# Opening of a fused mLSTM and mixture-of-experts kernel: where the first gate columns are made, and in which order the first units are loaded

## The edit

Four moves in the opening. (1) The transpose of the first columns is split: the bias columns are transposed after 60 of the 150 products of ones, and ScalarE copies them between the second and the third sigmoid piece. (2) The exponentials of the weight row and of the carry, the transpose of all 80 rows, the 24 products of ones and the 12 carry products go from before the first unit's scores and decays to behind them. (3) The loads of unit 0 wait until the last piece of `o_tok` has landed, those of units 1 and 2 until unit 0 has landed. (4) VectorE's rows for the later chunks and its copy of `c_all` go behind the first probabilities, `gate_shares` behind the first `combine`, and GpSimd's first `mask` ahead of its first `weigh_v`.

```diff
@@ -77,7 +77,7 @@
     NOWHERE = 100000.0
     NEG = -1.0e30
 
-    GATE_COLS, GATE_G, GATE_C, GATE_BIAS = 11, 17, 18, 21
+    GATE_BIAS0, GATE_COLS, GATE_G, GATE_C, GATE_BIAS = 10, 11, 17, 18, 21
 
     CONST_ONES, CONST_IDENT, CONST_SPREAD, CONST_SET, CONSTS = 1, 5, 7, 9, 12
     EMPTY = BATCHES
@@ -98,6 +98,7 @@
     DOT_TILES = 2
     PE_TILES = [NT * c + DOT_TILES for c in range(BLOCKS1 - 1)] + list(range(TILES - NT, TILES))
 
+    WARM_FIRST = 60
     WARM_SHORT, WARM_COLS, WARM_GAP, WARM_LONG = 150, 24, 6, 50
 
 
@@ -276,6 +277,8 @@
         sig_done = sem("sig_done")
         cols_pe = sem("cols_pe")
         carry_pe = sem("carry_pe")
+        bias0_pe = sem("bias0_pe")
+        bias0_done = sem("bias0_done")
         bias_pe = sem("bias_pe")
         cols_done = sem("cols_done")
         carry_done = sem("carry_done")
@@ -366,8 +369,10 @@
             sp.wait_ge(mask_rows, BATCHES)
             sp.wait_ge(g_lo_done, 1)
             load_g(0, 0)
+            sp.wait_ge(o_in[O_PIECES - 1], 16)
             load_unit(0, 0)
             load_g(0, 1)
+            sp.wait_ge(unit_in[0], UNIT_LOADS)
             load_unit(0, 1)
             load_unit(0, 2)
             sp.wait_ge(g_lo_done, 2)
@@ -432,9 +437,16 @@
                 for _ in range(products):
                     pe.matmul(ps_before[:, 0:right.shape[1]], left, right, start=True, stop=True)
 
+            def first_bias():
+
+                pe.wait_ge(pool_const, CONST_IDENT)
+                pe.wait_ge(gate_step, GATE_BIAS0)
+                pe.transpose(ps_upd[:, 0:BH], rows3[0:BH, 0:P], ident[0:BH, 0:BH]).then_inc(bias0_pe, 1)
+
             def first_columns():
 
                 pe.wait_ge(gate_exp, 1)
+                pe.wait_ge(bias0_done, 1)
                 pe.transpose(ps_upd[:, 0:80], rows3[:, 0:P], ident[0:80, 0:80]).then_inc(cols_pe, 1)
 
             def carry_columns():
@@ -508,6 +520,10 @@
                     other_columns()
                 if not last:
                     spread_g(i, r + 1, 0)
+                if opening == 0:
+                    keep_warm(WARM_COLS, ones[:], ones[:])
+                    first_columns()
+                    carry_columns()
                 if opening == 1:
                     pe.wait_ge(state_done, 1)
                 if opening is None:
@@ -553,13 +569,12 @@
 
 
             pe.wait_ge(pool_const, CONST_ONES)
-            keep_warm(WARM_SHORT, ones[:], ones[:])
+            keep_warm(WARM_FIRST, ones[:], ones[:])
+            first_bias()
+            keep_warm(WARM_SHORT - WARM_FIRST, ones[:], ones[:])
             pe.wait_ge(pool_const, CONST_SPREAD)
             spread_g(0, 0, 0)
             spread_g(0, 0, 1)
-            keep_warm(WARM_COLS, ones[:], ones[:])
-            first_columns()
-            carry_columns()
             scores(0, 0)
             attend(0, 0, opening=0)
             attend(0, 1, opening=1)
@@ -805,16 +820,13 @@
             act.wait_ge(mask_rows, 1)
             act.activation(g_rows[1][:], g_rows[0][:].bitcast(F32), ACT.Copy).then_inc(mask_rows, 1)
             for piece in range(O_PIECES):
+                if piece == O_PIECES // 2:
+                    act.wait_ge(bias0_pe, 1)
+                    act.activation(cols3[:, 0, 0:BH], ps_upd[:, 0:BH], ACT.Copy).then_inc(bias0_done, 1)
                 act.wait_ge(o_in[piece], 16)
                 s = sig[:, piece * UNITS // O_PIECES:(piece + 1) * UNITS // O_PIECES, :]
                 act.activation(s, s, ACT.Sigmoid).then_inc(sig_done, 1)
-            act.wait_ge(gate_step, GATE_COLS)
-            act.activation(rows3[32:48, 0:P], warg[:, 0:P], ACT.Exp).then_inc(gate_exp, 1)
-            act.wait_ge(gate_step, GATE_C)
-            act.activation(c_scale[:], c_arg[:], ACT.Exp).then_inc(carry_exp, 1)
-            act.wait_ge(cols_pe, 1)
-            act.activation(cols3[:, 0, :], ps_upd[:, 0:80], ACT.Copy).then_inc(cols_done, 1)
-            act.wait_ge(cols_done, 1)
+            act.wait_ge(bias0_done, 1)
 
             def decays(i, r, halves=range(2)):
 
@@ -842,6 +854,12 @@
                                ACT.Copy).then_inc(xt_hi_done, 1)
 
             decays(0, 0)
+            act.wait_ge(gate_step, GATE_COLS)
+            act.activation(rows3[32:48, 0:P], warg[:, 0:P], ACT.Exp).then_inc(gate_exp, 1)
+            act.wait_ge(gate_step, GATE_C)
+            act.activation(c_scale[:], c_arg[:], ACT.Exp).then_inc(carry_exp, 1)
+            act.wait_ge(cols_pe, 1)
+            act.activation(cols3[:, 0, 32:80], ps_upd[:, 32:80], ACT.Copy).then_inc(cols_done, 1)
             decays(0, 1)
             act.wait_ge(bias_pe, 1)
             act.activation(cols3[:, 1:, 0:BH], ps_t[:, BH:CHUNKS * BH].rearrange("p (c g) -> p c g", g=BH),
@@ -1050,9 +1068,9 @@
             pool.wait_ge(gate_step, GATE_G)
             pool.tensor_tensor(later_chunks, g_sum[:, later].rearrange("h (c t) -> h c t", t=P),
                                d_start[:, 1:].unsqueeze(2).broadcast_to([BH, CHUNKS - 1, P]), ALU.add)
+            mask(0)
             pool.wait_ge(cols_done, 1)
             weigh_v(0)
-            mask(0)
             weigh_v(1)
             mask(1)
             pool.wait_ge(gate_step, GATE_BIAS)
@@ -1294,11 +1312,6 @@
 
             g_parts(later)
             dve.wait_ge(pool_const, CONSTS)
-            chain(dve.tensor_tensor(rows3[0:BH, later], gate_i[:, later], m_run[:, P + 1:S + 1], ALU.subtract))
-            bias_rows(later)
-            assert done[0] == GATE_BIAS
-            dve.wait_ge(carry_pe, 1)
-            dve.tensor_copy(c_all[:].rearrange("p n c -> p (n c)"), ps_first[0:GR, 0:BATCHES * 3 * CHUNKS]).then_inc(carry_done, 1)
             def gate_shares():
 
                 dve.wait_ge(small_in, 32)
@@ -1312,8 +1325,13 @@
                 dve.wait_ge(y_free, NT)
 
             probabilities(0, 0)
+            chain(dve.tensor_tensor(rows3[0:BH, later], gate_i[:, later], m_run[:, P + 1:S + 1], ALU.subtract))
+            bias_rows(later)
+            assert done[0] == GATE_BIAS
+            dve.wait_ge(carry_pe, 1)
+            dve.tensor_copy(c_all[:].rearrange("p n c -> p (n c)"), ps_first[0:GR, 0:BATCHES * 3 * CHUNKS]).then_inc(carry_done, 1)
+            combine(0, 0)
             gate_shares()
-            combine(0, 0)
             probabilities(0, 1)
             combine(0, 1)
             dve.wait_ge(cols_pe, 2)
```

## The computation

```python
# stage 1: recurrence per (batch, head), 768 steps
m_new  = maximum(f[t] + m, i[t])
f_stab = exp(f[t] + m - m_new);  i_stab = exp(i[t] - m_new)
C = f_stab * C + i_stab * outer(v[t], k[t])
n = f_stab * n + i_stab * k[t]
y[t] = sigmoid(o[t]) * (C @ q[t]) / maximum(abs(n @ q[t]), 1)
# stage 2: dense mixture, 4 experts, x is [1536, 320], w1 [320,1024], w2 [1024,320]
out += p[:, e] * (relu(x @ w1[e]) @ w2[e])
# stage 3: top-1 routed mixture, 8 experts of capacity 384
out[i] = gate[i] * (relu(x[i] @ w1[expert[i]]) @ w2[expert[i]])
```

## Baseline

| what | value |
|---|---|
| runs, us | 596.64, 596.65, 607.35 |
| median, us | 596.65 |
| profiled execution, span, us | 609.6 |
| PE, PEld busy | 98%, 96% |
| DVE, ACT, POOL busy | 50%, 35%, 33% |
| mean granted TensorE clock, profiled execution | 0.964 |
| PE share of the chain that ended last | 87% |

### One profiled run, no edit

The page is one execution under the profiler, slowest core; times in us unless marked ns, Lnnn a source line. Parts: engine busy times, 40 slices in busy tenths (PEclk is TensorE's granted clock), DMA queues, the critical chain, the costliest instruction groups (busy, mean ns, idle before and its releaser), DMA issues.

```text
span 609.6 us, 10939 instructions
## 1 busy us (share of the span) xinstructions
PE 596.7 (98%) x4081; PEld 587.4 (96%) x4081; DVE 306.2 (50%) x700; ACT 215.0 (35%) x469; POOL 199.4 (33%) x221
## 2 busy tenths in 40 slices
PE   9999999999999999999999999999999998999996
PEld 9999998999999999999999999999989998899996
DVE  8455876223323322332332335876644498965472
ACT  6424575213312311321331231231305385646341
POOL 4243648111101101101110110242241567775461
PEclk9657999999999999999999999999989998999999
DMA  8743653981011011101101100111124657664400
GB/s 234 182 127 110 183 206 122 360 331 48 0 47 48 4 43 47 47 1 47 47 0 47 47 13 37 48 52 75 48 73 136 227 161 247 230 235 161 144 16 16
DMA packets 21699, 64.78 MB, mean 106 GB/s; under 512 B 3354, under 2 KB 11267, under 8 KB 21536
## 3 DMA queue, kind: packets, MB, share of 16 engines
q1 hardware_dynamic: 19744, 60.24, 30.9%
q0 software_dynamic: 1920, 4.07, 1.8%
HBM read 53.42 MB, written 13.01 MB: 109 GB/s over the span
## 4 chain that ended last, share of the span: by engine, by line
PE 87%; ACT 3%; DVE 3%; DMA 2%; issue 2%; POOL 1%; SPq 0%; POOLq 0%; DVEq 0%; ACTq 0%
PE bank L583 27%; PE bank L598 9%; PE bank L600 9%; PE bank L599 9%; PE bank L586 4%; PE bank L585 4%; PE bank L539 4%; PE bank L755 3%; PE bank L754 3%; PE bank L753 3%; PE bank L493 2%; PE bank L670 2%; PE bank L482 2%; PE bank L527 2%; PE bank L519 1%
## 5 line engine op out<-in xcount | busy, mean ns | idle before, releaser
L877 ACT ACTIVATE h_hi<-bank 128x384 fp32r<-128x384 f32 x192 | 94.7, 493 | 304.9 <-PE bank L586 304.9
L1336 DVE SCALAR_TENSOR_TENSOR h_lo<-bank,h_hi 128x384 fp32r<-128x384 f32 x192 | 105.8, 556 | 113.8 <-ACT h_hi L877 113.2
L990 POOL TENSOR_TENSOR w_lo_odd<-stage,w_hi_odd 128x512 fp32r<-128x512 f32 x24 | 31.3, 1303 | 147.0 <-DVE w_hi_odd L1286 119.6
L990 POOL TENSOR_TENSOR w_lo_even<-stage,w_hi_even 128x512 fp32r<-128x512 f32 x24 | 32.3, 1345 | 119.0 <-DVE w_hi_even L1286 105.4
L583 PE MATMUL bank<-xt_hi,w_hi_even 128*128 (+2 forms) x192 | 64.7, 337 | 3.2 <-DVE h_lo L1336 2.1
L583 PE MATMUL bank<-xt_hi,w_hi_odd 128*128 128x384 f32 (+2 forms) x192 | 63.2, 329 | 1.3 <-DVE h_lo L1336 1.3
L583 PE MATMUL bank<-xt_hi,w_lo_even 128*128 (+2 forms) x192 | 63.1, 329 | 0.0
L583 PE MATMUL bank<-xt_lo,w_hi_even 128*128 (+2 forms) x192 | 63.1, 329 | 0.0
L583 PE MATMUL bank<-xt_lo,w_hi_odd 128*128 128x384 f32 (+2 forms) x192 | 61.8, 322 | 0.0
L583 PE MATMUL bank<-xt_hi,w_lo_odd 128*128 128x384 f32 (+2 forms) x192 | 61.8, 322 | 0.0
L1345 DVE SCALAR_TENSOR_TENSOR acc<-bank,prob,acc 128x320 f32 (+1 forms) x36 | 19.9, 552 | 81.6 <-PE bank L600 81.6
(11 more groups left out here) (213 smaller groups left out, 1392.2 us busy)
## 6 DMA issues: line engine op xcount, KB each, us to landing
stage<-w_moe SPq DMA_DIRECT2D x48, 704.0 KB, 4.1
kvq<-kvq_tok SPq DMA_DIRECT2D x10, 516.0 KB, 4.6
slot_rows<-empty_row SPq DMA_DIRECT2D x1, 4632.0 KB, 23.2
x_slot<-slot_rows SPq DMA_DIRECT2D x24, 193.0 KB, 4.2
qk_pair<-qk_pair_t SPq DMA_DIRECT2D x24, 192.0 KB, 3.5
sig<-o_tok SPq DMA_DIRECT2D x4, 480.0 KB, 5.0
out<-empty_row SPq DMA_DIRECT2D x2, 960.0 KB, 19.7
wg_rows<-w_gate_rows SPq DMA_DIRECT2D x1, 1280.0 KB, 9.6
```

Of the source, the lines that this page charges most:

```text
L877: act.activation(h_hi[:, f, :], ps_h[f % 3][:, 0:BLOCK], ACT.Relu).then_inc(h_hi_done, 1)
L990: return pool.tensor_tensor(w1_lo[w][:, :, cols], raw1[:, 0:2, :], w1_hi[w][:, 0:2, cols].bitcast(F32), ALU.subtract)
L1336: dve.scalar_tensor_tensor(h_lo[:, f, :], ps_h[f % 3][:, 0:BLOCK], 0.0, h_hi[:, f, :].bitcast(F32), ALU.max, ALU.subtract).then_inc(h_done, 1)
```

## On the chip

New time over old: 1.0109, so slower.

| | before | after |
|---|---|---|
| runs | 7 | 7 |
| median, us | 598.46 | 605.23 |
| lowest to highest, us | 596.64 to 607.35 | 600.62 to 610.97 |
| profiled execution: time / span, us | not recorded / 609.6 | 600.62 / 598.9 |
| its mean granted clock | 0.964 | 0.992 |

The changed kernel is slower: 1.0109 times the kernel before, 95% interval 1.0057 to 1.0160.

The account below looks back on a forecast made before the run. Unit 0's landing was taken to bound the opening, with TensorE busy nearly without a gap after it. 3.2 us added less 2.0 gained lost 1.2 us, balanced by about 1.5 us of spared clock fall: 596.8 us, range 592.5 to 602.5.

Parts of the forecast that it names:

- the kind of path loss: Opening, between scores and state update: 24 products of ones, transpose and 12 carry products add 3.2 us; net loss 1.2 us.
- what the earlier load gives back: Opening, unit 0's load: landing near 13 us, first scores at about 13.6 us instead of 15.57, about 2 us earlier.
- VectorE's moved work: Opening, VectorE's moved rows and gate shares: claimed to have slack, or nearly so; no time given.
- the step from denser work to a spared fall of the clock: Denser TensorE work ahead of 16 us could spare part of the clock's fall at 15 to 20 us, about 1.5 us.
- The strongest way to the other side: Opening: wait among first ones products, carry products in dense stretch bring clock 0.50; 608 us; over 2% slower given 0.04.

## Review

### Why the prediction was wrong

**The main cause.** The changed kernel takes 1.0109 times the time before (1.0057 to 1.0160; medians 605.23 and 598.46 us) for two reasons that add up. The mean time of its runs is 606.2 us, against 599.7 us of 104 runs of the kernel before. A line through all 264 runs measured, with one slope and a level for each kernel, splits those 6.4 us. 2.4 us are more time on TensorE's path at equal clock (levels at full clock of 596.5 and 594.0 us). The other 4.0 us are time at the lower clock: the mean granted clock fell from 0.9880 to 0.9796, at 4.76 us for each 1%. With 7 runs after, the first carries an error of 0.7 us and the second one of about 3 us.

**Right: the kind of path loss.** The prediction said that the 24 products of ones, the transpose and the carry products move from a wait ahead of the first unit's load onto the path behind it, 3.2 us, and that an earlier load gives only part of it back. The kernel with this move and the bias split it needs, its load waits and the gate shares' place undone, stood at 596.5 us at full clock, 2.5 us above the kernel before: the whole path part. Splitting off the bias columns alone measured nothing (594.3 us), and the gate shares put back changed the level of the changed kernel by 0.2 us.

**Mis-sized: what the earlier load gives back.** The prediction put 2.0 us, from scores at 15.57 us to scores at 13.6 us, and so a net loss of 1.2 us. Two things were off. The load was taken to land near 13 us; in the trace after the change TensorE waits for it until 13.92 us. And 15.57 us was a late start among executions of that opening. It was not a matter of the clock, which was still 1.00 there, in the execution that the prediction was read from:

```profile
15.00:16.00 1.00, 0.71 (x9) 0.62 (x10) 0.89 (x2) 1.00 (x6) 0.34 (x1) 1.00 1.26 263
16.00:17.00 1.00, 1.00 (x15) 0.78 (x11) 0.00 (x0) 0.41 (x2) 0.65 (x2) 0.65 0.86 152
```

In that execution TensorE waited 0.29 us for the load. In a second one of the unchanged kernel the carry products ran until 15.1 us and the scores followed at 15.16 us without a wait; three kernels with the same opening, whose products of ones differ only behind it, had them at 15.21 to 15.26 us. Against that one the change gives back 1.24 us, and 3.2 less 1.24 is 1.9 us; traces at full clock on both sides show 1.74 us at the first products with v (17.55 and 19.29 us). A wait of 0.70 us for VectorE stands ahead of unit 1's products in the trace after, where the prediction had said that VectorE's moved work had slack or nearly so, but undoing it moved no time that could be measured.

**Failed: the step from denser work to a spared fall of the clock.** The prediction held that denser TensorE work ahead of 16 us could spare part of the fall at 15 to 20 us, about 1.5 us, and that this balances the path loss. It went the other way. One of 7 runs after the change had a mean clock of 0.989 or more (a high clock), against 65 of 104 before. The change does not make TensorE's work ahead of 16 us denser: between 10 and 15 us it is busy for 3.70 us, where it was busy for all 5.00. The 24 dense products of ones and the transpose and the narrow carry products (6 columns each) go behind the scores, and waits of 1.30 and 0.70 us come into TensorE's stream. Three measurements show that the clock part hangs on how sparsely TensorE is fed in the opening and the units behind it, by waits and narrow products:

- The kernel before without its 24 products of ones, which compute nothing: median 604.28 us, against 597.11 us beside it, mean clock 0.976 and no high clock in 6 runs, though it is 1.0 us faster at equal clock.
- The changed kernel without the same 24 products: no run under 607.02 us, mean clock 0.973. Against the changed kernel's 0.980 this is inside the scatter; against the 0.988 of the kernel before it is not.
- The changed kernel with 56 more products of ones in its sparse places: mean clock 0.992 in place of 0.980, 10 of 12 high clocks in place of 1 of 7, and a median of 602.59 us in place of 605.23 us, with more work.

Which of the sparse places brings the fall is not settled. With the 24 products moved from behind the first scores into the wait for the load, that wait shrank to 0.25 us and the mean clock was still 0.974. But in two traces of the changed kernel without its load waits the clock fell at 14.3 and 14.8 us, behind waits of 2.33 and 1.81 us for the load and before the columns and the carry. Both the wait and the sparse stretch behind the scores remain possible causes.

**The load order.** Both load waits put on the kernel before gave a median of 604.56 us, with 1.0 us more at equal clock. The wait of units 1 and 2 for unit 0 alone gave 602.74 us, 0.8 us more at equal clock and 1 of 12 high clocks; in its trace the g rows queued behind these loads come late and TensorE waits 1.03 us for them in unit 1. The wait of unit 0 for o alone had 3 of 12 high clocks and no cost at equal clock. How it acts on the clock is not settled, as TensorE had no wait in that trace. Nor do the parts add up: with both load waits taken out of the changed kernel the clock stayed at 0.980 (6 runs), so the shares of columns and loads in the clock part are not separated. The load order is no measurable share of the path part (596.4 us at full clock without the waits, 596.5 with them).

**What the range missed.** The strongest way to the other side came nearest: a wait among the first products of ones and the carry products in the dense stretch bring the lower clock into most executions, with 608 us. A lower clock did come, in 6 of 7 runs. Its first cause measured nothing (with the bias columns split off alone the mean clock was 0.987); its second was not measured apart from the rest of that move, which with the bias split gave a mean clock of 0.982 and 6 of 13 high. It was priced as a rare case and left outside a range that ended at 602.5 us; the median is 605.23 us, between the two. The forecast was also counted from 596.65 us, the median of three runs; seven runs of the kernel before gave 598.46 us.

**The page beside it.** The Trainium skill, TensorE: Matmul & The Clock Gate, section "What's actually happening", says that the chip's watch on activity runs free of the kernel's start, so that one kernel sees the changes of clock at different times. The runs agree so far as one program gave mean clocks from 0.970 to 0.998; that this is where in the watch a run began, no run here shows. The same page's table "Why this matters for your kernels" ties a fall in mid-kernel to idle gaps between bursts of matmuls. The traces here say more: with the kernel before changed only so that unit 0's loads wait for o to land, TensorE was busy for all of 10 to 25 us, and its clock fell to 0.50. Its section "Terms" prices time at the lower clock at half of it. By the fit, 1% of about 600 us of mean clock is 12 us at the lower level and costs 4.76 us, 0.40 for each us, a little under the page's half. An execution of the kernel before at full clock waits 0.36, 0.50 and 0.80 us between 27 and 33 us, which are time that a slower TensorE can use; that goes the same way.

### What to carry to other kernels

Take a start time that a prediction rests on from more than one execution. One of this kernel had TensorE waiting 0.29 us for a load at 15.57 us, another had the scores at 15.16 us right behind TensorE's own stream, both at a granted clock of 1.00. Give the profiled execution's place among the timed runs, by its mean clock. Work moved from ahead of a load's landing to behind it cost nearly its full length here, less what the earlier start of the scores gave back (3.2 less 1.2 us estimated, 2.4 us measured). Products that compute nothing can be worth several us where they stand ahead of waits and narrow products, and cost about their length elsewhere, so count runs by clock, and compare levels at equal clock, before calling a reordering good or bad.

### What the runs showed of the hardware that was not expected

- Leaving out 24 products of ones (1.51 us long, which cost some 1.0 us at equal clock) raised the median by 7.2 us (597.11 to 604.28).
- TensorE's clock fell from 2.4 to 1.2 GHz (1.00 to 0.50 in the rows) with TensorE busy 5.00 us of every 5, in a stretch of products with 6, 16 and 41 columns and of scores and state updates. Once low it stayed low for some 7 us in the changed kernel's profiled execution, some 24 us with the 24 products taken out of the kernel before, and over 35 us in one with columns and carry moved alone, although PE was busy throughout.
- No single wait decides it: the clock fell at 14.3 and 14.8 us behind waits of 2.33 and 1.81 us, and stayed at 1.00 until 26 us in an execution with waits of 1.30 and 0.70 us.
- The mean clock alone, from 0.959 to 0.998 over all runs, accounts for the spread of the runs of one kernel (595.87 to 608.41 us before) but for a scatter of 0.83 us.
